# Block attention inside a feed-forward stage: last value products and next first score products in one TensorE visit

**Trace summary.** How to read it: one execution, slowest core, us unless ns; L and a number is a source line. 1 busy time by engine, 2 the same in 40 slices (tenths; PEclk the granted TensorE clock), 3 DMA queues, 4 the chain that set the end, 5 groups by cost and what they waited for, 6 DMA issues and landing times.

```text
span 1684.0 us, 26088 instructions
## 1 busy us (share of the span) xinstructions
PE 1670.7 (99%) x9554; PEld 1372.2 (81%) x9554; DVE 874.5 (52%) x1386; ACT 536.3 (32%) x856; POOL 409.2 (24%) x686
## 2 busy tenths in 40 slices
PE   7999999999999999999999999999999999999999
PEld 6888888888888888888888888888888888888887
DVE  6765546453645545362224455565556555565552
ACT  3543333334333333333332211242213222232112
POOL 3126766666766700000500010011001010000000
PEclk9999999999999999999999999999999999999999
DMA  9524444343534432112324565526553555426521
GB/s 215 138 50 126 113 113 117 108 103 111 119 92 128 99 76 38 47 24 109 117 82 131 181 181 145 154 65 211 155 156 92 170 169 157 131 76 174 155 72 50
DMA packets 263774, 200.01 MB, mean 119 GB/s; under 512 B 198496, under 2 KB 198496, under 8 KB 261600
## 3 DMA queue, kind: packets, MB, share of 16 engines
q1 hardware_dynamic: 240800, 132.17, 31.0%
q0 software_dynamic: 17472, 57.17, 10.4%
q10 hardware_dynamic: 5376, 8.91, 1.4%
HBM read 155.19 MB, written 42.99 MB: 118 GB/s over the span
## 4 chain that ended last, share of the span: by engine, by line
PE 97%; SPq 1%; DVE 0%; DMA 0%; ACT 0%; issue 0%; ACTq 0%
PE acc L515 41%; PE hb L515 39%; PE ab L515 16%; PE ab L533 1%; PE ab L561 1%; SPq L255 0%; DMA q_first<-in_q 0%; SPq L339 0%; PE acc L544 0%; ACT tmp L788 0%; ACT hid L791 0%; DVE hid L1008 0%; ACT tmp L785 0%; PE acc L561 0%; DVE qt L954 0%
## 5 line engine op out<-in xcount | busy, mean ns | idle before, releaser
L515 PE MATMUL hb<-x,w 128*128 128x512 f32 x1728 | 419.4, 391 | 3.1 <-DVE w L958 1.9
L515 PE MATMUL acc<-hid,w 128*128 128x512 f32 x1728 | 420.2, 392 | 0.0
L515 PEld LDWEIGHTS hb<-x,w 128*128 128x128 f32 x1728 | 323.6, 188 | 73.8 <-DVE w L958 2.5
L515 PEld LDWEIGHTS acc<-hid,w 128*128 128x128 f32 x1728 | 321.3, 188 | 68.2
L1008 DVE TENSOR_TENSOR hid<-tmp,hid 128x512 fp32r<-128x512 f32 x144 | 111.3, 773 | 384.1 <-ACT hid L791 383.2
L515 PE MATMUL acc<-w,hid 128*128 128x512 f32 x1296 | 303.6, 389 | 0.0
L515 PEld LDWEIGHTS acc<-w,hid 128*128 128x128 f32 x1296 | 243.3, 188 | 50.5
L515 PE MATMUL hb<-xc,w_slot 128*128 128x512 f32 x1008 | 246.4, 389 | 0.0
L515 PE MATMUL ab<-xc,w_slot 128*128 128x512 f32 x1008 | 246.0, 389 | 0.0
L515 PEld LDWEIGHTS hb<-xc,w_slot 128*128 128x128 f32 x1008 | 189.0, 188 | 40.3 <-issue 1.2
L515 PEld LDWEIGHTS ab<-xc,w_slot 128*128 128x128 f32 x1008 | 189.2, 188 | 39.2
(11 more groups left out here) (108 smaller groups left out, 1346.3 us busy)
## 6 DMA issues: line engine op xcount, KB each, us to landing
w_slot<-sums SPq DMA_DIRECT2D x384, 256.0 KB, 2.8
sums<-cut_out POOLq DMA_DIRECT2D x96, 256.0 KB, 2.9
vn<-in_v SPq DMA_DIRECT2D x136, 64.0 KB, 2.7
mid<-y_raw ACTq DMA_DIRECT2D x8, 1024.0 KB, 3.8
b_raw<-mid POOLq DMA_DIRECT2D x4, 2048.0 KB, 8.6
out<-y_out POOLq DMA_DIRECT2D x64, 128.0 KB, 2.8
qn<-in_q SPq DMA_DIRECT2D x120, 64.0 KB
kn<-in_k SPq DMA_DIRECT2D x112, 64.0 KB
```

Source lines behind the costliest of these rows:

```text
L515: mm = nc.tensor.matmul(dst, stat[a], mov[b], start=first and i == 0, stop=last and i == 2, skip_group_check=more)
```

**Old kernel.**

| | before |
|---|---|
| time, median of 3 runs | 1684.08 us (1682.58 to 1686.26) |
| the profiled execution's own time | 1685.56 us |
| its span | 1684.0 us |
| its mean granted TensorE clock | 0.998 |
| PE busy | 1670.7 us (99%) |
| DVE busy | 874.5 us (52%) |
| ACT busy | 536.3 us (32%) |
| POOL busy | 409.2 us (24%) |
| PE's share of the chain that ended last | 97% |
| tile from 410.84 to 503.67 us (place 0 to the next place 0) | 92.83 us |
| PE, a place without a visit, 440.21 to 442.94 us | 2.73 us |
| PE, place 28 of that tile, 492.68 to 495.51 us | 2.83 us |
| DVE's first softmax step behind place 2 | begins at 421.77 us |
| DVE's waits, 100 to 840 us, for ACT hid, ACT x, ACT tmp | 352.6, 16.4, 4.9 us; none for a DMA |

**Computes.**

```python
# q, k, v: (8, 8, 576, 64); chunks of 64 tokens
scores = (1 / sqrt(64)) * q_c @ k_c.T
attn = exp(scores - max(scores)); attn = attn / (sum(attn) + 1e-09)
x = (attn @ v_c), heads side by side          # (4608, 512)
h = maximum(x @ w_in, 0.0)                    # d_ff 2048
x = h * h @ w_out1
g = x @ w_gate; val = x @ w_val               # d_ff 1536
out = (g * sigmoid(g) * val) @ w_out2
```

**Patch.** The unit after the last, c = 4, is now the next tile's first. Its q and k are transposed at place 24, its scores and softmax stand at 26, the transposes of its probabilities at 27, and its value products stay behind place 8 of the next tile. The first tile still does unit 0 at places 0 to 3, and the last tile that prepares another does nothing for a unit 4. At place 26 VectorE and ScalarE take the value products' parts before the score's, while TensorE makes the scores first, as in every visit.

```diff
-    def behind(place):
-
-        return [(c, part) for part in (TURN_QK, SCORE, WEIGH, NORMALIZE, TURN_PROBS) for c in range(UNITS)
-                if FIRST + PERIOD * c + AFTER[part] == place]
+    LAST_VISIT = FIRST + PERIOD * (UNITS - 1) + AFTER[WEIGH]
+
+    def behind(place, first, last):
+
+        def runs(c, part):
+            if c == 0 and part != WEIGH:
+                return first
+            return c < UNITS or part != WEIGH and not last
+
+        parts = (TURN_QK, WEIGH, SCORE, NORMALIZE, TURN_PROBS) if place == LAST_VISIT else (TURN_QK, SCORE, WEIGH, NORMALIZE, TURN_PROBS)
+        return [(c, part) for part in parts for c in range(UNITS + 1)
+                if runs(c, part) and FIRST + PERIOD * c + AFTER[part] == place]
...
-            def tile1(t, p, more):
+            def tile1(t, p, more, first=False, last=False):
...
-                    parts = behind(place) if more else []
+                    parts = sorted(behind(place, first, last), key=lambda a: a[1] == WEIGH) if more else []
...
-            tile1(0, 0, True)
+            tile1(0, 0, True, first=True)
...
-            tile1(LAST - 1, 1, True)
+            tile1(LAST - 1, 1, True, last=True)
```

More of the change, by code:

```diff
@@ L795, in round_w1, with tile1 @@
                 nc.scalar.activation(w1[i // 2][:, i % 2, 0, :], w1_raw[i // 2][:, i % 2, 1, :], ACT.Copy).then_inc(w1_hi, 1)
-            def tile1(j, p, more, first=False):
+            def tile1(j, p, more, first=False, last=False):
                 t = 2 * j + p
@@ L803, in tile1 @@
                         relu_square(t, f)
-                    for c, part in behind(place) if more else []:
+                    for c, part in behind(place, first, last) if more else []:
                         n = UNITS * (t + 1) + c
@@ L836, in _ @@
                 tile1(j + 1, 0, True)
-            tile1(PAIRS - 1, 1, True)
+            tile1(PAIRS - 1, 1, True, last=True)
             tile1(PAIRS, 0, False)
@@ L1009, in cut_hidden, with tile1 @@
                                         ALU.subtract).then_inc(h_lo, 1)
-            def tile1(t, p, more, first=False):
+            def tile1(t, p, more, first=False, last=False):
                 for place, (kind, f) in enumerate(ROW):
```

**Estimate beforehand.** The prediction took TensorE to bound the kernel: 0.39 us a joined visit plus 0.11 us at the next hidden block, 0.50 us for each of seven merges, is 3.5 us less, giving 1680.6 us, range 1678.9 to 1682.9.

**Effect.** Run time stayed within half a per cent, down by 0.23%.

The changed kernel takes 1680.33 us (median of 11 runs, 1679.35 to 1682.61) against 1684.67 us (1682.58 to 1686.26, 11 runs) for the kernel before in the same comparison. The ratio is 0.9977, with a 95% interval of 0.997 to 0.9984: 2.7 to 5.1 us less. So the changed kernel is faster, clear of noise, by some 0.23% (0.16 to 0.30%).

A forecast was written before the change was run, and what follows sets the result against it.

The forecast's parts named there:

- TensorE alone sets the end: First feed-forward stage: TensorE is busy 107.97 of each 108 us, so only its own time counts unless something makes it wait.
- A merge saves 0.39 us in the visit and at its edges: Around visits: extras of 0.85 and 0.86 us alone become 1.32 us joint, saving 0.39 us.
- The excess at the next hidden block goes too, 0.11 us: Place 28 takes 2.83 instead of 2.72 us, needing VectorE's low part of x; a longer visit should remove this 0.11 us.
- Seven merges, 0.50 us each, 3.5 us: Over the tiles: forty visits become 33, so seven merges at 0.50 us each give 3.5 us.
- A crowded tile end could hold the hidden block back, up to 1699.6 us: Tile end: hidden block or output copies late by one place, 2.72 us, seven times, about 1699.6 us; slower had chance 0.05.
- The delayed low part: Tile end, VectorE: the hidden block's low part, delayed by the moved softmax, ends at 500.9, before ScalarE's square at about 502.3.
- The loads need not hurry: Inputs: VectorE waits only for ScalarE, and the closest reload, twelve places, exists already.
- The chance was split between faster and the same: Whole kernel: faster 0.50, within 0.2% 0.45, slower 0.05, as the forecast lies on the bound of 0.2%.

**Why the prediction was right, and which term was too small.**

The main cause is the fixed cost of a visit, which lies mostly at its edges. TensorE is the only engine that sets the end here, busy 99% of the span before and after, with the same 9554 matmuls, so the time can only fall by what it loses between them. In the trace before, the two places around a lone visit took 6.29 or 6.30 us, around a joint one 6.76 us, and without a visit 5.44 us: extras of 0.85, 0.86 and 1.32 us. Joining two lone visits saves 0.85 + 0.86 - 1.32 = 0.39 us, and the change does it seven times, 2.7 us of the 4.3 us measured. Of the 0.39 us some 0.16 us lie in the visits themselves (0.63 + 0.62 us alone, 1.09 us joined, from the first small product to the next long one), and the rest in the long products beside them. With the seven joined visits parted again by two long matmuls and all else as changed, the kernel took 1683.71 us against 1683.33 us for the kernel before on that chip: the gain was gone, though the softmax stood in its new place. In the trace of that run 2.6 us came back at the parted visits and 1.2 us as the wait that is the second cause below. With all 31 joint visits parted the kernel took 1692.15 us, 8.8 us above that kernel before: the two places around such a visit took 7.13 us instead of 6.76 us, at the tile's end as well as inside it.

What makes the edge dear: one matmul of 64x64 in 32-bit floats, put between long products, cost 0.48 us, while a whole set of such products cost 0.85 us. Between two long blocks, most of a lone visit is therefore spent on getting in and out. A matmul of the same 64 columns in the full shape and the long products' own type cost 0.14 us, the 64x64 shape added 0.24 us and the 32-bit type 0.13 us. The Trainium skill (TensorEngine Tiling (Array Packing), Key Properties) says that changing the tiling mode, not just the tile, drains TensorE. The 0.24 us agree with that, but no run here separates a drain from other costs of the small shape.

The second cause is a wait that the prediction named and mis-sized. The next tile's first hidden block needs the low part of x. The chain to it starts when the hidden block at place 26 ends: three steps of ScalarE for that block, its copy of x, two steps of VectorE. A lone visit and the output block give this chain 0.63 + 2.87 us of cover, a joint one 1.09 + 2.85 us, and the low part is then ready 0.59 us before the hidden block starts, instead of 0.14 us. The prediction took 0.11 us for the wait from one tile. Over the first seven tiles of the trace before, places 27 and 28 exceed 2.857 and 2.72 us, which they take without a wait, by 1.42 us, 0.20 us a tile. In one tile it was 0.53 us, mostly since VectorE's step in the chain took 1.08 us instead of 0.69, beside a step of GpSimd from 397.80 to 398.54 us. Its rows before the change:

```profile
398.01 1.08 DVE L1008 TENSOR_TENSOR hid<-tmp,hid 128x512 fp32r<-128x512 f32 x1 [4.75 <-ACT hid L791]
399.01 0.68 DVE L1003 TENSOR_TENSOR x<-ab,x 128x512 fp32r<-128x512 f32 x1
```

The same step averages 768 ns while GpSimd cuts weights (120 to 620 us) and 693 ns after it (640 to 760 us). The Trainium skill (SBUF — State Buffer, SBUF: two separate sides) has a port pair that VectorE, with two inputs in SBUF, and GpSimd take in turn, each for a whole instruction. The trace is in keeping with it: this step stood beside GpSimd's for 0.53 us (398.01 to 398.54) and took 0.39 us more. No run takes GpSimd's work away, so contention as the cause of the longer step is not shown by an experiment. With the last unit's value products one place earlier and nothing joined, the wait was gone and the kernel took 1682.12 us against 1683.33 us. These medians alone are not clear of noise (2.9 us less to 0.3 us more), but the loop in its trace was 1.40 us shorter than that of the kernel before, as the wait says.

Point by point:

- TensorE alone sets the end: right. The moved softmax fills VectorE from 488.95 to 496.56 us at the tile's end, and TensorE's blocks from place 28 to place 31 of that tile keep their 2.72 us.
- A merge saves 0.39 us in the visit and at its edges: right. The joint visit at the tile's end took 6.75 us, and parting it brought 0.39 us back.
- The excess at the next hidden block goes too, 0.11 us: the mechanism held, the size did not; it is 0.20 us a tile, since place 28 of one undisturbed tile was taken for all.
- Seven merges, 0.50 us each, 3.5 us: 2.7 us and 1.4 us are 4.1 us. The loop in the trace after is 3.92 us shorter than in the trace before, as three of its blocks took some 0.3 us more (two of 2.86 and 2.85 us in a row and one of 2.79, instead of 2.72). They stand where TensorE's loop over pairs of tiles begins its next pass; the profile names no engine that it waited for, and the cause stays open. The forecast of 1680.6 us stands beside 1680.33 us measured. The two medians lie 4.3 us apart, not 3.5; the forecast started from 1684.08 us, and the kernel before was 1684.67 us in the comparison. So it is partly luck that the time came within 0.3 us: the start was 0.6 us too low and the gain 0.8 us too small, and the two errors nearly cancel.
- A crowded tile end could hold the hidden block back, up to 1699.6 us: it did not. The delayed low part ended at 497.28 us, 1.33 us before ScalarE's next square needed it, against 1.4 us by the forecast.
- The loads need not hurry: right. TensorE waited for nothing between 50 and 860 us in the trace after.

The chance was split between faster and the same, because 3.5 us lay on the bound of 0.2% (3.4 us); with the wait averaged over tiles, 4.1 us would have leaned to faster. The measured 0.23% lies just beyond the bound, and its interval (0.16 to 0.30%) holds it, so the runs hardly settle this choice. Of the 5.4 us between the two profiled spans, 1.13 us lie in the opening and 0.35 us behind the loop. The loop's start moves by itself: it stood at 41.74 to 43.74 us in six traces whose opening is the same code, so the opening's 1.13 us belongs to the execution and not to the change; 0.9 us of it arise from 24 to 36 us, and from 28 to 32 us the granted clock was 0.50 before and 0.81 after. The 0.35 us are unexplained.

**What to carry to other kernels.**

Where TensorE is the limit and small products of another shape are tucked between long ones, count the visits as well as the matmuls: take the time of the blocks around a visit, less the same blocks without one, for a lone and for a joint visit, and the difference is the price of each visit saved. A longer visit may also cover a chain that another engine started at its front. When such a wait is read from a trace, average it over all repeats, since one repeat can be far from the next: here the wait was 0.53 us in one tile and 0.12 us in the following one.

**What the runs showed that was not expected.**

- A single 64x64 matmul in 32-bit floats between long products costs 0.48 us, though a set of sixteen of them costs 0.85 us; even a full-shape one of 64 columns in the long products' type costs 0.14 us.
- Moving the scores ahead of the hidden block's end brings back the wait at place 28 (2.86 us instead of 2.73 in the same tile), though TensorE reaches that place 0.39 us later: what counts is how much work stands behind the event that starts the other engines' chain.
- The clock goes with most of the opening's difference. In the stretch from 28 to 32 us, after TensorE had waited 2.07 us for VectorE's transposes, the granted clock was 0.50 in the trace before, which is the lower level of 1.2 GHz; in the trace after, with a wait of 1.89 us at the same place, its mean was 0.81 there. The value products at 29.81 us took 1.13 us in the one, those at 29.60 us took 0.69 us in the other, with the same code. The length of that wait does not decide it: in the run with the last visit parted it was 1.79 us and the clock 0.50 again.
